# Staggered attention units, w_out pieces in thirds, weights of the second network by pairs, and one product moved from GpSimd to VectorE

### What does this kernel compute?

```python
# attention in chunks of 32 queries, keys: 8 memory + 16 left + 32 + 8 right
for c in range(768 // 32):
    scores = (q_c @ k_full.T) / sqrt(64)            # k_full = mem_k ++ k[context]
    a = softmax(scores)
    out[:, :, chunk] = a @ v_full
x = out.reshape(3072, 512)
x = (sigmoid(x @ w_gate) * (x @ w_val)) @ w_out     # d_ff 1536 (network A)
h = x @ w_in                                        # d_ff 2048 (network B)
g = (a0 + a1*h + a2*h**2 + a3*h**3) / (1 + |b0||h| + |b1|h*h + 1e-6)
out = g @ w_out2
```

### Which lines change?

1. The two units of a pair run half a round apart, each phase with a "third" of a w_out piece (four matmuls) behind it, in place of both units together with whole pieces. The first stage has five warm-up products at each of these places, in place of ten at three places a pair.
2. Pieces are issued as thirds between steps of the chains too, after the second, fourth and sixth product; the two last pieces of a stage's half 1 move into the next stage's first pair of chains, and operands T3 and T4 of a stage are made behind the start of its first chain. copy-outs go to four buffers, not two.
3. Network B's weights are loaded and split as pairs (512 KB a load, 128x1024 a split), in a new order. Five loads come while the last chains run, and seven buffers hold the rest.
4. The product quad * |h| of network B runs on VectorE, and GpSimd has no work in network B.
5. Activation tables are loaded by hand at the end of the chains and of attention.

```diff
 B11, B21, T2, T1, T3, B22, T4 = range(PROD)
+
+HI_ORDER = {B11: 0, B21: 1, T2: 2, T1: 3, B22: 4, T3: 5, T4: 6}
 ORING = 3
-BRING = 4
-WARM = 10
+WARM = 5
+PIECES = 2 * TA * NS
+
+
+
+B_ORDER = [0, 1, 6, 7, 8, 9, 2, 3, 4, 5, 10, 11, 12, 13, 14, 15]
+B_RANK = {j: o for o, j in enumerate(B_ORDER)}
+B_EARLY, BRING = 5, 7
 
...
+            def load_early(o):
+                sp.wait_ge(pv_done, UNITS * NS)
+                sp.wait_ge(t_made, 8 * NS)
+                sp.dma_start(raw_b(o), wb[B_ORDER[o]].rearrange("e p n -> p e n")).then_inc(early_loaded[o], 16)
+
+            def load_braw(o):
+                if o < B_EARLY + BRING:
                     sp.wait_ge(m_done, PROD * CHAINS * NS)
-                wait(sp, bw_lo, n - BRING + 1)
-                sp.dma_start(braw[:, n % BRING, :], wb[n // 2, n % 2]).then_inc(braw_loaded[n % BRING], 16)
+                else:
+                    sp.wait_ge(bw_lo, o - BRING + 1)
...
                 weight_sums(c)
 
-            def denominator(t, i):
-                n, s = 16 * t + i, i % 2
-                pool.wait_ge(q1_done, n + 1)
-                nc.gpsimd.tensor_tensor(quad[s], quad[s], habs[s], ALU.mult).then_inc(q2_done, 1)
-
-            for i in range(LAG):
-                denominator(0, i)
-            for i in range(LAG, TB + LAG):
-                denominator(0, i)
-            with pool.Fori(1, NT - 1) as t:
-                for i in range(LAG, TB + LAG):
-                    denominator(t, i)
-            for i in range(LAG, TB):
-                denominator(NT - 1, i)
...
-                copy_out_a(2 * s + 1, 0)
+                n, c = piece_of(s, 0, TA - 2), CHAINS * (s + 1) + 1
+
+                def at_middle(p, place):
+                    if place == 0:
+                        split_wout(n + 2 * p + 2)
+                        if p:
+                            split_wout(n + 2 * p + 3)
+                    if p == 0:
+                        if place == 1:
+                            copy_out_a(2 * s, 0)
+                            copy_out_a(2 * s, 1)
+                        elif place == 2:
+                            split_wout(n + 3)
+                            split_w(c, 0)
+                    elif p == 1:
+                        if place == 1:
+                            split_w(c, 1)
+                        elif place == 2:
+                            split_w(c, 2)
+                            split_w(c, 3)
+                    elif place:
+                        split_x(s + 1, B11 if p == 2 else B21, place - 1)
+                        if p == 3 and place == 2:
+                            split_wout(n + 10)
+
+                attention(UNITS * (s + 1), at_middle)
+                nc.scalar.preload_act_table_set("sigmoid_and_others")
+                split_wout(n + 11)
+                for o in (T2, T1):
+                    split_x(s + 1, o, 0)
+                    split_x(s + 1, o, 1)
+                split_wout(n + 12)
+                split_x(s + 1, B22, 0)
+                split_x(s + 1, B22, 1)
+                split_wout(n + 13)
             for i in range(NQ):
                 quad_a(NQ * (NS - 1) + i)
 
 
-            nc.scalar.preload_act_table_set("natural_log_exp_and_others")
...
+            def split_b(o):
+                j = B_ORDER[o]
+                if o < B_EARLY:
+                    act.wait_ge(early_loaded[o], 16)
+                else:
+                    act.wait_ge(braw_loaded[o % BRING], 16 * (1 if o < B_EARLY + BRING else 2))
+                b_free(act, o)
+                nc.scalar.activation(weights[:, 2 * j:2 * j + 2, 0, :], raw_b(o), ACT.Copy).then_inc(bw_hi, 1)
+
...
+            def split_b(o):
+                j = B_ORDER[o]
+                dve.wait_ge(bw_hi, o + 1)
+                nc.vector.tensor_tensor(weights[:, 2 * j:2 * j + 2, 1, :], raw_b(o),
+                                        weights[:, 2 * j:2 * j + 2, 0, :].bitcast(F32), ALU.subtract).then_inc(bw_lo, 1)
+
+            n = piece_of(NS - 1, 0, TA - 2)
+            split_b(0)
+            split_wout(n + 2)
...
             def first_stage(t, i):
                 n, s = 16 * t + i, i % 2
                 h = ps_h[:, i % 4, :]
+                dve.wait_ge(q1_done, n + 1)
+                nc.vector.tensor_tensor(quad[s], quad[s], habs[s], ALU.mult).then_inc(q2_done, 1)
                 dve.wait_ge(lin_done, n + 1)
                 nc.vector.tensor_tensor(poly[s], poly[s], h, ALU.mult).then_inc(v_done, 1)
                 dve.wait_ge(v_done, n + 1)
...
@@ -1037,103 +1127,97 @@
                         last = nc.tensor.matmul(dst, w_h[k], xop[:, m, 1, k, :], start=False, stop=k == 1,
                                                 skip_group_check=True)
                     last.then_inc(m_done, 1)
-
-            def out_piece(s, half, f, groups=(0, 1, 2)):
-
-
-                n, u = piece_of(s, half, f), NQ * s + f // 2
-                blk = 2 * s + half
+                    if m in (M2, M5, M3) and n >= 0:
+                        third(n, m // 2)
+
+            def third(n, g):
+
+
+                s, half, f = n // (2 * TA), n // TA % 2, n % TA
+                u, blk = NQ * s + f // 2, 2 * s + half
                 if half:
-                    h_h, h_l = hid1[:, f, 0, :], hid1[:, f, 1, :]
-                    need = 4 * NQ * (s + 1)
+                    h = [hid1[:, f, part, :] for part in range(2)]
+                    need = 4 * u + (2 if f % 2 else 3)
                 else:
-                    h_h, h_l = hid0[:, f % 2, 0, :], hid0[:, f % 2, 1, :]
+                    h = [hid0[:, f % 2, part, :] for part in range(2)]
                     need = 4 * u + (4 if f % 2 else 1)
 
                 def w_at(part, m):
                     return wout[:, n % ORING, part, P * m:P * (m + 1)]
 
-                if 0 in groups:
+                if g == 0:
                     pe.wait_ge(wo_lo, n + 1)
                     pe.wait_ge(hid_hi, need)
+                if f == TA - 1:
+                    if g == 0:
+                        pe.wait_ge(hid_lo, need)
+                    for i in range(4 * g, 4 * g + 4):
+                        m, product = divmod(i, 3)
+                        last = nc.tensor.matmul(ps_y[:, m, :], w_at(product % 2, m), h[product // 2], start=False,
+                                                stop=product == 2)
+                        if product == 2:
+                            last.then_inc(bank_done, 1)
+                    return
+                if g < 2:
                     if f == 0:
-                        wait(pe, copied_act, 2 * blk)
-                        wait(pe, copied_dve, 2 * blk)
-                if f == TA - 1:
+                        wait(pe, copied_dve if g else copied_act, 2 * blk)
+                    for m in (2 * g, 2 * g + 1):
+                        nc.tensor.matmul(ps_y[:, m, :], w_at(0, m), h[0], start=f == 0, stop=False)
+                        nc.tensor.matmul(ps_y[:, m, :], w_at(1, m), h[0], start=False, stop=False)
+                else:
                     pe.wait_ge(hid_lo, need)
                     for m in range(4):
-                        dst = ps_y[:, m, :]
-                        nc.tensor.matmul(dst, w_at(0, m), h_h, start=False, stop=False)
-                        nc.tensor.matmul(dst, w_at(1, m), h_h, start=False, stop=False)
-                        nc.tensor.matmul(dst, w_at(0, m), h_l, start=False, stop=True).then_inc(bank_done, 1)
-                    return
-                for group in groups:
-                    if group < 2:
-                        for m in (2 * group, 2 * group + 1):
-                            nc.tensor.matmul(ps_y[:, m, :], w_at(0, m), h_h, start=f == 0, stop=False)
-                            nc.tensor.matmul(ps_y[:, m, :], w_at(1, m), h_h, start=False, stop=False)
+                        last = nc.tensor.matmul(ps_y[:, m, :], w_at(0, m), h[1], start=False, stop=False)
+                    last.then_inc(o_done, 1)
+
+            def attention(first, fill):
+
+
+                for p in range(UNITS // 2):
+                    a, b = first + 2 * p, first + 2 * p + 1
+                    scores(a)
+                    fill()
+                    if p:
+                        turn(b - 2, False)
                     else:
-                        pe.wait_ge(hid_lo, need)
-                        for m in range(4):
-                            last = nc.tensor.matmul(ps_y[:, m, :], w_at(0, m), h_l, start=False, stop=False)
-                        last.then_inc(o_done, 1)
+                        fill()
+                    fill()
+                    turn(a, True)
+                    fill()
+                    scores(b)
+                    weigh_values(a)
+                    fill()
+                    fill()
+                    turn(b, True)
+                    turn(a, False)
+                    fill()
...
-                turn(b, False)
-            warm_up(3 * WARM)
+            warm_up(2 * WARM)
...
```

(203 more changed lines are left out.)

398 lines of the change are left out of this document (162 added, 236 removed).

### What does the profiler show before the change?

One profiled execution on the slowest core, in us unless ns is written; L12 is line 12 of the kernel. 1 busy time (PEld: TensorE's weight loads), 2 busy tenths in 40 slices (PEclk: granted clock), 3 DMA queues, 4 the chain that ended last, 5 costly groups with the idle time before them and its releaser, 6 DMA issues.

```text
span 1306.8 us, 21390 instructions
## 1 busy us (share of the span) xinstructions
PE 1200.6 (92%) x8244; PEld 980.4 (75%) x8244; DVE 940.0 (72%) x1313; ACT 748.1 (57%) x1246; POOL 255.3 (20%) x246
## 2 busy tenths in 40 slices
PE   8999999579999967699998899999999999999998
PEld 7877777467777755577776668878888888888886
DVE  3675665336666553566555669999999999999997
ACT  2464454225455432445444567777777777777775
POOL 1022230001332200033220002222222222222221
PEclk9999999779999988899999899999999999999999
DMA  7311322532124135221211750010010010100000
GB/s 277 116 49 65 130 73 90 170 125 89 57 73 140 63 131 180 67 98 60 67 57 41 249 201 1 1 65 1 1 64 0 0 64 0 64 0 0 33 1 33
DMA packets 40979, 97.82 MB, mean 75 GB/s; under 512 B 4544, under 2 KB 4544, under 8 KB 40896
## 3 DMA queue, kind: packets, MB, share of 16 engines
q1 hardware_dynamic: 40896, 96.69, 21.8%
HBM read 84.09 MB, written 12.58 MB: 74 GB/s over the span
## 4 chain that ended last, share of the span: by engine, by line
PE 46%; DVE 28%; ACT 15%; issue 6%; DMA 3%; SPq 0%; DVEq 0%; POOL 0%; ACTq 0%
DVE tmp L914 12%; PE ps_h L1030 9%; PE ps_h L1037 8%; PE ps_h L1032 8%; DVE tmp L910 5%; DVE tmp L907 5%; ACT tmp L593 5%; PE ps_y L1073 5%; ACT hid L598 4%; PE ps_y L1074 4%; ACT tmp L591 4%; PE ps_y L1078 4%; PE ps_y L1001 2%; DMA braw<-wb_l 2%; PE ps_h L993 1%
## 5 line engine op out<-in xcount | busy, mean ns | idle before, releaser
L340 POOL TENSOR_TENSOR tmp<-tmp 128x512 f32<-128x512 f32 x96 | 126.6, 1319 | 486.7 <-ACT tmp L582 486.7
L1030 PE MATMUL ps_h<-xop,wop 128*128 128x512 f32 x504 | 198.6, 394 | 15.6 <-ACT probs_t L408 11.2
L1032 PE MATMUL ps_h<-xop,wop 128*128 128x512 f32 x504 | 196.5, 390 | 0.0
L914 DVE SCALAR_TENSOR_TENSOR tmp<-tmp,coefs 128x512 f32<-128x512 f32 x96 | 165.9, 1728 | 3.4
L1037 PE MATMUL ps_h<-xop,wop 128*128 128x512 f32 x504 | 155.4, 389 | 0.0
L1142 PE MATMUL ps_h<-x_split,weights 128*128 128x512 f32 x384 | 149.6, 390 | 0.9 <-ACT x_split L546 0.9
L1143 PE MATMUL ps_h<-x_split,weights 128*128 128x512 f32 x384 | 149.4, 389 | 0.0
L1073 PE MATMUL ps_y<-hid,wout 128*128 128x512 f32 x264 | 115.9, 439 | 33.2 <-DVE stage_a L731 19.5
L327 POOL TENSOR_TENSOR rawp<-rawp 128x256 f32<-128x256 f32 x36 | 36.2, 1006 | 548.8 <-DMA rawp<-wgv_l 548.8
L1180 PE MATMUL ps_y<-weights,hid 128*128 128x512 f32 x360 | 140.3, 390 | 0.8 <-ACT hid L598 0.8
L1182 PE MATMUL ps_y<-weights,hid 128*128 128x512 f32 x360 | 140.1, 389 | 0.0
(11 more groups left out here) (90 smaller groups left out, 2363.7 us busy)
## 6 DMA issues: line engine op xcount, KB each, us to landing
rawp<-wgv_l SPq DMA_DIRECT2D x36, 512.0 KB, 3.3
oraw<-wo_l SPq DMA_DIRECT2D x72, 256.0 KB, 3.5
unit<-v_l SPq DMA_DIRECT2D x24, 520.0 KB, 5.0
unit<-k_l SPq DMA_DIRECT2D x24, 512.0 KB, 5.4
braw<-wb_l SPq DMA_DIRECT2D x32, 256.0 KB, 3.5
unit<-q_l SPq DMA_DIRECT2D x24, 256.0 KB, 4.0
x_stage<-y_dram SPq DMA_DIRECT2D x6, 1024.0 KB, 5.7
out<-stage SPq DMA_DIRECT2D x24, 256.0 KB, 2.2
```

The lines of the kernel that those rows point to most:

```text
L340: nc.gpsimd.tensor_tensor(quad[s], quad[s], habs[s], ALU.mult).then_inc(q2_done, 1)
L914: nc.vector.scalar_tensor_tensor(out=gout[s], in0=poly[s], scalar=a_raw[:, 0:1], in1=rec[s], op0=ALU.subtract, op1=ALU.mult).then_inc(g_do ...
L1030: nc.tensor.matmul(dst, w_h[k], xop[:, m, 0, k, :], start=first and k == 0, stop=False, skip_group_check=True)
L1032: nc.tensor.matmul(dst, w_l[k], xop[:, m, 0, k, :], start=False, stop=False, skip_group_check=True)
```

### How fast was the old version?

| | |
|---|---|
| time, median of 3 (lowest, highest) | 1308.89 us (1306.26, 1309.84) |
| profiled execution: its own time / span | 1308.63 / 1306.8 us |
| busy: PE / VectorE / ScalarE / GpSimd | 92% / 72% / 57% / 20% |
| network B, from about 771 us: PE / VectorE busy, 1000 to 1200 us | 198.90 / 192.59 of 200 us |
| TensorE at 2.4 GHz through most of the span; mean granted share at 250 to 300 us | 0.80 |
| one pair of units, PE: scores x128, turn x8, values x128, turn x8 (33 to 45 us) | 1.51, 1.23, 1.71, 1.04 us |
| start of the first chain of network A | about 64 us |
| TensorE's longest kinds of idle time: L1073 after stage_a on VectorE, L968 and L993 "issue", L1073 after wout on VectorE, L1030 after probs_t on ScalarE | 19.5, 18.4 and 17.8, 13.7, 11.2 us |

### Did it help?

Change in run time: -6.8%.

The changed kernel takes 1215.32 us (median of 4 runs, 1213.16 to 1226.77), the kernel before 1308.27 us (1306.26 to 1309.84): ratio 0.932, 95% interval 0.9266 to 0.9373, 93 us less. Two further executions of the changed kernel took 1218.77 and 1225.67 us. A "middle" is the attention between the chains of two stages. So a difference of a few us in the middles is not clear of noise.

What follows compares the result with a forecast made beforehand. It took TensorE to bound the chains and network B, latency the stretches between. Gains of 50 + 10 + 8 + 15 + 6 = 89 us gave 1220 us, range 1190 to 1256 us (95% faster, 1% the same, 4% slower).

Steps and rivals of the forecast that it cites:

- Middles: Attention between chains of two stages: thirds in the gaps and units half a round apart give back some 25 us, twice: 50 us.
- a danger of the new kernel: Loads of w_out pieces queue on the one DMA queue behind waits of attention loads; every middle grows by 10 us.
- First attention: First stage's attention before its first chain: 64 us, of which about 21 are units, loses 10 us.
- Small waits between chain steps: In the chains: waits, 11 us on ScalarE's snapshots and some on weights, are filled by thirds, gaining 8 us.
- Entry to network B: From 711 to 771 us, pieces wait behind single weight loads of 4.9 us; early loads save 15 us.
- Network B: Product moved to VectorE; TensorE is already busy 198.9 of 200 us, so only waits at block ends go, 6 us.
- That loop: Network B's loop over both engines, with the product on VectorE, falls from 5.3 to about 4.4 us a tile.
- The slow case of the prediction: Late w_out loads add 10 us to every middle, VectorE 0.1 us a tile in network B; other gains lost: about 1335 us.

### Why was the prediction right in its sum and wrong in parts of it?

The forecast was 1220 us (1190 to 1256), a gain of 89 us; the time was 1215.32 us, a gain of 93 us by medians and of 82 us in the profiled executions that the stages below are taken from. That the sum came out is in part luck: the first attention missed by 12 us and the chains by 6 us, while the middles, the entry to network B and network B gave 11 us more than their terms.

**Main cause.** 55.6 of the profiled 82 us come from the two stretches of attention between the chains, the middles (66.4 us shorter, 10.8 of them work moved elsewhere). The largest part shown is the loads of w_out pieces being in time. With only the order of these loads changed in the old kernel, the two stretches fell from 203.0 to 163.6 us and the time by 36 us, ratio 0.9717 (0.9687 to 0.9748). Before, ScalarE waited 29.9 and 31.3 us there for pieces whose loads stood behind attention loads and stores, and the attention copies stood behind that wait; TensorE idled and its granted clock averaged 0.83 and 0.85, against 0.94 and 0.92 with the new order alone. In the changed kernel ScalarE has no such wait left. Two limits: about half of TensorE's waits with no visible cause in the middles, 15.9 of 33.5 us, stay with the new order alone; and the changed kernel was never run with loads that came late (moved back in its queue they were still in time, and it took 1218.17 us), so the 39.4 us are the loads' worth in the old kernel and need not add up with the worth of the other steps. The Trainium skill, "TensorE: Matmul & The Clock Gate", section "Architectural detail: the array is 16× 32×32, not 1× 128×128", has ScalarE's and VectorE's queues as strictly first in, first out; the trace agrees: ScalarE's copy for TensorE begins 0.54 us after the blocked split, at 248.95 against 248.41 us, though what it copies was finished at 245.93 us.

**Middles, predicted 50 us, measured 55.6 net.** The size was near, the reason was not. The prediction gave it to thirds in the gaps and to units half a round apart, and had loads of w_out pieces only as a danger of the new kernel. They were the trouble of the old one. The offset helps too, by less than the load order: with both units of a pair together again, all else as changed, the kernel took 1244.75 us, the two middles 149.7 us, 11 to 25 us more than in five profiles with the offset (125.1 to 139.1 us), and the first attention 6.7 us more; part of it is waits for loads of v, 8.5 us in the second middle against 1.2 us. The wait of ScalarE for the loads, 61 us in two middles, was not among the rows that the prediction read; TensorE's rows said "issue". The share of thirds by themselves was not isolated: less the 39.4 us of the load order, 16 us of the net 55.6 are left for offset, thirds and buffers together, and by the shortest and longest middles measured 14 to 28 us.

**First attention, predicted -10 us, measured +2.2 us: missed.** The step that failed takes the gap between the stretch of 64 us and the 21 us of TensorE's work on its units as time that an offset can close. With two warm-up products a place, not five, TensorE was busy 20 us less, yet the first chain started only 3.6 us sooner. Put together again, the units needed 73.0 us, so the offset does help; the old arrangement had reached 64.1 us without it. Why is open.

**Small waits between chain steps, to be filled by thirds, predicted 8 us, measured 2.** The chains of stage 0 shrank from 149.5 to 146.5 us. Those of stages 1 and 2 grew by 11.6 us, 10.8 of it moved work. The filling itself worked: TensorE's waits in the chains were 15.6 us before, and 3.7 us of such waits are left. But a new wait of 3.7 and 4.0 us, which the prediction had at nothing, took most of it back. It lies in the first chain of stages 1 and 2, for a snapshot (ScalarE's copy of a partial sum, here to the tile probs), which stands on ScalarE behind operands that are now made after the chain has begun:

```profile
286.60 0.63 ACT L420 ACTIVATE xop<-x_raw 128x512 fp32r<-128x512 f32 x1 [4.38 <-DVE x_raw L744]
287.73 0.63 ACT L420 ACTIVATE xop<-x_raw 128x512 fp32r<-128x512 f32 x1 [0.50 <-DVE x_raw L744]
288.27 0.58 ACT L443 ACTIVATE probs<-ps_h 128x512 f32<-128x512 f32 x1
...
288.90 0.50 PE L1120 MATMUL ps_h<-xop,wop 128*128 128x512 f32 x1 [3.67 <-ACT probs L443]
```

**Entry to network B, predicted 15 us, measured 16.4.** TensorE's idle time fell from 13.3 to 1.7 us, its wait for split w_out pieces from 10.8 to 1.5 us, as the prediction's mechanism has it; the other 4.8 us are the same 173 matmuls at a granted clock of 1.00, not 0.94. But early loading, which the prediction named as the cause, is only 6 us of the 16.4 (the stretch takes 47.7 us when the same loads come late, and 41.8 us in the changed kernel). The other 10 us, from larger loads, more buffers and a new order together, were not taken apart.

**Network B, predicted 6 us, measured 10.1; by the product alone 12.0.** The mechanism was right. VectorE has one operation more a tile, and its busy time there falls from 506.0 to 469.9 us, since the operation beside GpSimd's product drops from 1.73 to 0.75 us. That loop was to fall from 5.3 to about 4.4 us a tile, but 0.7 us more and 1.0 us less make 5.0, and VectorE's busy time is 4.9 us a tile after, 5.3 before. It did not matter, as TensorE's floor of 24 matmuls at 0.226 us, 5.4 us a tile, held. With the product back on GpSimd network B took 537.6 us, against 525.6. The term was too small because it counted only waits at block ends; these were 7.1 us before and none after, and 7.4 us with the product back on GpSimd. The shorter round also shortens the tail: from the last start of a hidden product with the high parts to the end of the program it is 18.0 us before, 15.6 us after, and 19.6 us with the product back on GpSimd.

The slow case of the prediction, 10 us more in every middle and 0.1 us a tile in network B, adds up to about 1338 us, not 1335; none of it came.

### What carries over to other kernels?

Where an engine of an in-order program waits for a DMA, whatever stands behind it in its order waits too, and the engine that needs the result may show that as a wait with no visible cause; so look at the waits of every engine in the stretch, not only of the one that bounds it. Before rearranging phases, try the cheap change, an earlier place in the queue for the loads that are awaited: here two loads for each pair of units, moved in the queue, took off 36 us, where the whole change took off 93. A part of a schedule that fills idle time with other work (here five warm-up products, or two) can leave the length of the stretch nearly unchanged, which shows that something else sets it.

### What did the runs show of the hardware?

VectorE's operation with one tile, a constant and a second tile as inputs takes 0.75 us alone and 1.73 us when GpSimd's product of 1.32 us starts 0.07 us before it; the like operations just ahead of it (0.69 and 0.70 us in that run) are not longer, since GpSimd is idle then. So an operation of 0.69 us more on VectorE made VectorE's total smaller by 36 us. The Trainium skill, "SBUF — State Buffer", section "🔬 SBUF: two separate sides", describes the ports that VectorE and GpSimd share as an exclusive lock, for an operation with two inputs in SBUF as well, where the second one waits for the whole instruction of the first. VectorE's operation here has two inputs in SBUF and GpSimd's product reads SBUF, and the trace of the kernel before agrees in the main: GpSimd's instruction ran from 899.45 to 900.74 us, VectorE's from 899.52 to 901.29 us. It ends 0.55 us after GpSimd's, less than the 0.75 us that it takes alone, so the excess of 0.98 us is shorter than the 1.22 us that the two overlap.

```profile
899.45 1.29 POOL L340 TENSOR_TENSOR tmp<-tmp 128x512 f32<-128x512 f32 x1 [3.99 <-ACT tmp L582]
899.52 1.77 DVE L914 SCALAR_TENSOR_TENSOR tmp<-tmp,coefs 128x512 f32<-128x512 f32 x1
```
